# Attention: value groups held over to the next unit, and the next unit's tails turned one step earlier

## What was changed

The pairs i = 0 and 1 have both their value groups computed two steps later, as before. Of pair i = 2 the second group is held over one step more, and so is that of pair i = 3: the single tile's step now has one value group, the next unit's first step two (the second of pair 2 and the first of pair 3), its second step two (the second of pair 3 and the single tile's). The single tile has a buffer of its own for its turned probabilities (`pf`). The next unit's tails are turned in the fourth pair's step, into other PSUM columns, and copied there by VectorE; the single tile's scores wait for those copies.

```diff
--- before.py
+++ after.py
@@ -44,6 +44,8 @@
 TAIL = SEQ - 4 * P
 QR, KR, TR = 0, 4, 8
 FULL = MID
+HELD = FULL - 2
+EARLY = FULL - 1
 STEPS = MID + 1
 US = 2 * STEPS
 UT = 2 * QT
@@ -178,6 +180,7 @@
             ex = [sb(f"ex{i}", [P, SEQ]) for i in range(2)]
             pr = [sb(f"pr{i}", [P, 2 * SEQ]) for i in range(2)]
             pt = [sb(f"pt{i}", [P, 9, P]) for i in range(2)]
+            pf = sb("pf", [P, 9, P])
             ov = [sb(f"ov{i}", [P, QT, DH + 1]) for i in range(2)]
             den = [sb(f"den{i}", [P, QT]) for i in range(2)]
             rec = [sb(f"rec{i}", [P, QT]) for i in range(2)]
@@ -318,6 +321,10 @@
 
             return front[:, n % 2:n % 2 + 2, :]
 
+        def tail_of(n, c):
+
+            return near(n)[:, OFF:OFF + HALF] if c else front[:, 2 * (n % 2), 4 * HALF:5 * HALF]
+
         def by_halves(a, n):
 
             return a[:, :, 0:n * HALF].rearrange("p c (k m) -> p c k m", m=HALF)
@@ -353,6 +360,10 @@
         def sides(j):
 
             return (0, SEQ) if j % 2 == 0 else (SEQ, 0)
+
+        def pt_of(j):
+
+            return pf if j % STEPS == FULL else pt[j % STEPS % 2]
 
         def own_blocks(j, t):
 
@@ -570,6 +581,7 @@
                 u = 2 * h + bp
                 wait(sp, s_tk, u + 1)
                 wait(sp, s_tt, u + 1)
+                wait(sp, s_tq, u + 1)
                 if not last:
                     load_qk(h + 1, bp)
                 if not (last and bp == 1):
@@ -876,24 +888,34 @@
             pe.wait_ge(s_t0, 32)
             prep(front[:, 1, :], 0, TR, 1).then_inc(s_tt, 1)
 
+            def groups_of(j):
+
+                b = j // STEPS
+                lo0, lo1 = ([(kb, 6 * a + kb) for kb in range(4)] + [(8, 6 * a + 4)] for a in range(2))
+                hi0, hi1 = ([(8, 6 * a + 5)] + [(4 + kb, 6 * a + kb) for kb in range(4)] for a in range(2))
+                if j % STEPS == FULL:
+                    return [(lo0, lo1)]
+                return [(lo0, lo0), (hi1, hi1)] if j % 2 == 0 else [(hi0, hi0), (lo1, lo1)]
+
+            def value_group(j, c, to, slot):
+
+                halves = groups_of(j)[c]
+                for n in range(5):
+                    for half in range(2):
+                        lo = half * HALF
+                        p, v = halves[half][n]
+                        last = pe.matmul(ob(to, slot, lo, lo + HALF), pt_of(j)[:, p, half_at(p, lo):half_at(p, lo) + HALF], vv[j // STEPS][:, v, :],
+                                         start=n == 0, stop=n == 4)
+                return last
+
             def values(j, to):
 
-                bp, i, _ = at(j)
-                lo0, lo1 = ([(kb, 6 * b + kb) for kb in range(4)] + [(8, 6 * b + 4)] for b in range(2))
-                hi0, hi1 = ([(8, 6 * b + 5)] + [(4 + kb, 6 * b + kb) for kb in range(4)] for b in range(2))
-                if i == FULL:
-                    groups = [(0, (lo0, lo1))]
-                elif j % 2 == 0:
-                    groups = [(0, (lo0, lo0)), (1, (hi1, hi1))]
-                else:
-                    groups = [(0, (hi0, hi0)), (1, (lo1, lo1))]
-                for c, halves in groups:
-                    for n in range(5):
-                        for half in range(2):
-                            lo = half * HALF
-                            p, v = halves[half][n]
-                            last = pe.matmul(ob(to, c, lo, lo + HALF), pt[j % 2][:, p, half_at(p, lo):half_at(p, lo) + HALF], vv[bp][:, v, :],
-                                             start=n == 0, stop=n == 4)
+                i = j % STEPS
+                if i > HELD:
+                    value_group(j - 1, 1, to, 1)
+                last = value_group(j, 0, to, 0)
+                if i < HELD:
+                    last = value_group(j, 1, to, 1)
                 return last
 
             def scores(h, j, zero_h, last):
@@ -951,13 +973,18 @@
                     last = pe.transpose(blk(n, c), pr[j % 2][half_of(c), 4 * P:5 * P], ident[half_of(c), half_of(c)])
                 last.then_inc(s_tc, 1)
 
-            def prep_halves(to, at_col, bp, first, n):
+            def prep_halves(to, bp, first, n):
 
                 for t in range(n):
                     for c in range(2):
                         rs = half_of(c)
-                        last = pe.transpose(to[:, c, at_col + t * HALF:at_col + (t + 1) * HALF], raw[bp][rs, first + t, :], ident[rs, rs])
+                        last = pe.transpose(to[:, c, t * HALF:(t + 1) * HALF], raw[bp][rs, first + t, :], ident[rs, rs])
                 return last
+
+            def turn_tails(bp, n, c):
+
+                rs = half_of(c)
+                return pe.transpose(tail_of(n, c), raw[bp][rs, TR, :], ident[rs, rs])
 
             def turn_keys(bp, n):
 
@@ -986,6 +1013,8 @@
                     if not (zero_h and bp == 0):
                         pe.wait_ge(s_td, u + 1)
 
+                if i == FULL and not last_unit(last, bp):
+                    wait(pe, s_td, u + 2)
                 if not (zero_h and j < 2):
                     wait(pe, s_ea, n - 1)
                 if zero_h and j == 1:
@@ -997,9 +1026,7 @@
                 if i == FULL and not last_unit(last, bp):
                     wait(pe, s_raw[1 - bp], 64 * (h + 1))
                     wait(pe, s_prob, done - 1)
-                    prep_halves(fetched(j), 0, 1 - bp, QR, 4).then_inc(s_tq, 1)
-                    wait(pe, s_rt[1 - bp], 64 * (h + 1))
-                    prep_halves(fetched(j), 4 * HALF, 1 - bp, TR, 1).then_inc(s_tt, 1)
+                    prep_halves(fetched(j), 1 - bp, QR, 4).then_inc(s_tq, 1)
 
                 if not (zero_h and j < 1):
                     if zero_h and j == 1:
@@ -1009,11 +1036,16 @@
                         if i == 1 and not last_unit(last, bp):
                             wait(pe, s_kd, u + 2)
                     wait(pe, s_prob, done if i == 0 else done - 1)
+                    if i == EARLY and not last_unit(last, bp):
+                        wait(pe, s_rt[1 - bp], 64 * (h + 1))
+                        turn_tails(1 - bp, j + 1, 0)
                     if i == 0:
                         turn_shared((j - 1) % US, j + 1)
                     turn_blocks((j - 1) % US, 0, j + 1).then_inc(s_tb, 1)
                     if i != 0:
                         wait(pe, s_prob, done)
+                        if i == EARLY and not last_unit(last, bp):
+                            turn_tails(1 - bp, j + 1, 1).then_inc(s_tt, 1)
                         turn_shared((j - 1) % US, j + 1)
                         turn_blocks((j - 1) % US, 1, j + 1).then_inc(s_ta, 1)
                 if i == 0 and not last_unit(last, bp) and not (zero_h and j == 0):
@@ -1415,27 +1447,28 @@
 
             def pair_blocks(j, n):
 
-                act.copy(pt[j % 2][:, 8, :].rearrange("p (c m) -> p c m", c=2), blks(n)).then_inc(s_blk, 1)
+                act.copy(pt_of(j)[:, 8, :].rearrange("p (c m) -> p c m", c=2), blks(n)).then_inc(s_blk, 1)
 
             def outputs(h, j, src):
 
                 bp, i, _ = at(j)
                 if i == 0 and not (isinstance(h, int) and h == 0):
                     act.wait_ge(s_norm, 3 * (2 * h + bp - 1))
-                if i == FULL:
-                    act.copy(ov[bp][:, MID, :], ob(src, 0)).then_inc(s_ov, 1)
+                if i == HELD:
+                    act.copy(ov[bp][:, i, :], ob(src, 0)).then_inc(s_ov, 1)
                 else:
-                    act.copy(ov[bp][:, i:i + STEPS + 1:STEPS, :], src[:, O0:O0 + 2 * (DH + 1)].rearrange("p (c d) -> p c d", c=2)).then_inc(s_ov, 1)
+                    step = STEPS if i < HELD else STEPS - 1
+                    act.copy(ov[bp][:, i:i + step + 1:step, :], src[:, O0:O0 + 2 * (DH + 1)].rearrange("p (c d) -> p c d", c=2)).then_inc(s_ov, 1)
 
             def evacuate(j, n, t):
 
                 to = own_turned(j, t)
-                return act.copy(pt[j % 2][:, to:to + 4, half_of(0)], in_blocks(turned(n, t, 0, to)))
+                return act.copy(pt_of(j)[:, to:to + 4, half_of(0)], in_blocks(turned(n, t, 0, to)))
 
             def evacuate_high(j):
 
                 k = 4 * tiles_in(j)
-                return act.copy(pt[j % 2][:, 0:k, half_of(1)], in_blocks(TURN[:, 0:k * HALF]))
+                return act.copy(pt_of(j)[:, 0:k, half_of(1)], in_blocks(TURN[:, 0:k * HALF]))
 
             def step(h, j, zero_h, last=False):
                 n = US * h + j
@@ -1447,7 +1480,7 @@
                 if not (zero_h and j < 3):
                     outputs(h if j >= 3 else h - 1, (j - 3) % US, near(j))
                 if i == FULL and not (last and bp == 1):
-                    act.wait_ge(s_tt, 2 * h + bp + 2)
+                    act.wait_ge(s_tq, 2 * h + bp + 2)
                     queries(1 - bp, j)
                 turning_keys = i == 0 and not (zero_h and j == 0) and not (last and bp == 1)
                 if not (zero_h and j < 1):
@@ -1736,7 +1769,7 @@
 
             def tails(bp, j):
 
```

(7 more changed lines are left out.)

## The program it belongs to

```python
scores = scale * np.matmul(q, k.transpose(0, 1, 3, 2))        # (4, 8, 576, 576), head size 64
thresh = np.max(scores, axis=-1, keepdims=True) - tau
scores = np.where(scores >= thresh, scores, -1000000000.0)
scores = scores - np.max(scores, axis=-1, keepdims=True)
attn = np.exp(scores)
attn = attn / (np.sum(attn, axis=-1, keepdims=True) + 1e-09)
x = np.matmul(attn, v)                                        # the attention's output
...
x = _moe_ref(x=x, **moe_kwargs)                               # 8 experts, one for each token
return _moe2_ref(x=x, **moe2_kwargs)                          # 4 experts, all for each token
```

## The kernel as it stood

| what | value |
|---|---|
| time, median of 3 runs | 1355.61 us (1354.79 to 1356.76) |
| profiled execution, its own time | 1354.95 us |
| its span | 1353.2 us |
| TensorE busy, whole span | 1338.0 us (99%) |
| VectorE, ScalarE, GpSimd busy | 978.6 us, 689.8 us, 181.5 us |
| 50 to 100 us: TensorE, VectorE, ScalarE busy | 49.06, 43.10, 43.40 us of 50 |
| 100 to 200 us: TensorE, VectorE, ScalarE busy | 98.23, 85.94, 87.25 us of 100 |
| granted TensorE clock, 50 to 200 us | 1.00 |

### Its profile

The page is one execution under the profiler, slowest core; times in us unless marked ns, Lnnn a source line. Parts: engine busy times, 40 slices in busy tenths (PEclk is TensorE's granted clock), DMA queues, the critical chain, the costliest instruction groups (busy, mean ns, idle before and its releaser), DMA issues.

```text
span 1353.2 us, 30119 instructions
## 1 busy us (share of the span) xinstructions
PE 1338.0 (99%) x11096; PEld 1173.0 (87%) x11096; DVE 978.6 (72%) x1483; ACT 689.8 (51%) x1273; POOL 181.5 (13%) x330
## 2 busy tenths in 40 slices
PE   8999999999999999999999999999999999999999
PEld 6777777778888888899899898989898989989897
DVE  7888888857777877898584848766575788475662
ACT  7888888846666666564241426233232444142330
POOL 3222222222222122511000000200000020000000
PEclk9999999989999999999999999999999999999999
DMA  4333333129988899823111121413121231122111
GB/s 98 78 74 72 72 72 72 35 68 364 314 280 276 278 301 302 290 79 110 63 63 62 62 82 59 160 44 119 42 88 62 78 110 63 62 63 77 46 63 47
DMA packets 170312, 160.72 MB, mean 119 GB/s; under 512 B 89824, under 2 KB 122944, under 8 KB 170240
## 3 DMA queue, kind: packets, MB, share of 16 engines
q1 hardware_dynamic: 163216, 140.65, 33.3%
q0 software_dynamic: 5824, 18.83, 3.9%
q10 hardware_dynamic: 1200, 0.26, 0.1%
HBM read 143.58 MB, written 16.12 MB: 118 GB/s over the span
## 4 chain that ended last, share of the span: by engine, by line
PE 94%; DVE 3%; ACT 1%; issue 1%; DMA 0%; POOL 0%; DVEq 0%; ACTq 0%; POOLq 0%
PE front L1327 6%; PE front L1326 6%; PE front L1325 6%; PE back L1255 6%; PE back L1257 6%; PE back L1256 6%; PE back L895 6%; PE front L1196 3%; PE front L1197 3%; PE front L1195 3%; PE back L1326 3%; PE back L1327 3%; PE back L1325 3%; PE front L922 3%; PE front L1257 2%; PE front L1255 2%
## 5 line engine op out<-in xcount | busy, mean ns | idle before, releaser
L1255 PE MATMUL back<-x2h,w1h 128*128 128x384 f32 x480 | 160.8, 335 | 0.2 <-DVE two L2093 0.2
L1257 PE MATMUL back<-x2h,w1l 128*128 128x384 f32 x480 | 160.6, 334 | 0.0
L1256 PE MATMUL back<-x2l,w1h 128*128 128x384 f32 x480 | 160.5, 334 | 0.0
L1327 PE MATMUL front<-dn_h,h2l 128*128 128x512 f32 x368 | 143.6, 390 | 0.0
L1326 PE MATMUL front<-dn_l,h2h 128*128 128x512 f32 x368 | 143.5, 390 | 0.0
L1325 PE MATMUL front<-dn_h,h2h 128*128 128x512 f32 x368 | 143.4, 390 | 0.0
L1653 ACT COPY one<-front 128x384 f32<-128x384 f32 x48 | 22.6, 470 | 206.8 <-PE front L1257 206.8
L850 POOL DMA_INDIRECT out<-rows,out_i x15 | 20.0, 1333 | 698.2 <-DVE rows L2085 696.3
L895 PE MATMUL back<-vv,pt 128*64 128x65 f32 x2860 | 100.8, 224 | 0.1
L1968 DVE TENSOR_TENSOR w1l<-w1r,w1h 128x1024 fp32r<-128x1024 f32 x84 | 97.5, 1216 | 0.0
L1588 ACT CAST w1h<-w1r 128x1024 fp32r<-128x1024 f32 x84 | 82.3, 1048 | 27.0 <-DVE w1r L1958 27.0
(11 more groups left out here) (321 smaller groups left out, 3682.1 us busy)
## 6 DMA issues: line engine op xcount, KB each, us to landing
early<-in_moe_w SPq DMA_DIRECT2D x64, 512.0 KB, 5.9
ring<-in_moe_w SPq DMA_DIRECT2D x64, 512.0 KB, 6.2
w1r<-in_moe_w SPq DMA_DIRECT2D x48, 512.0 KB, 3.7
dn_r<-in_moe_w SPq DMA_DIRECT2D x48, 512.0 KB, 5.3
tokens_x<-x_nat SPq DMA_DIRECT2D x16, 288.0 KB, 4.4
vv<-in_v SPq DMA_DIRECT2D x32, 128.0 KB, 2.3
raw<-in_k SPq DMA_DIRECT2D x30, 128.0 KB, 2.7
raw<-in_q SPq DMA_DIRECT2D x30, 128.0 KB, 2.6
```

Source lines behind the costliest of these rows:

```text
L1255: pe.matmul(to[:, 0:CH], w1h[:, w, kk, fs], x2h[:, x, kk, :], start=start and kk == 0, stop=False, skip_group_check=not start)
L1256: pe.matmul(to[:, 0:CH], w1h[:, w, kk, fs], x2l[:, x, kk, :], start=False, stop=False, skip_group_check=not start)
L1257: last = pe.matmul(to[:, 0:CH], w1l[:, w, kk, fs], x2h[:, x, kk, :], start=False, stop=kk == 1, skip_group_check=not start)
L1327: last = pe.matmul(to, h2l[:, f, ts], w2_block(dn_h, f), start=False, stop=n == KF - 1)
```

## Measured

The edit hardly moved the run time (+0.33%).

| | before | after |
|---|---|---|
| time, median | 1355.61 us (1354.79 to 1356.85, 7 runs) | 1359.82 us (1359.43 to 1363.64, 7 runs) |
| ratio, 95% interval | | 1.0033 [1.0023, 1.0043] |
| profiled execution: span | 1353.2 us | 1357.7 us |
| first matmul of the first line of the experts' stage | 317.3 us | 321.7 us |

What follows compares the result with a forecast made beforehand. TensorE, busy nearly all the time, was taken to bound the attention, with ScalarE's serial chain holding the step after the single tile's. 0.6 + 0.09 - 0.26 = 0.43 us a unit, 6.5 us over 15 boundaries: 1362.0 us, range 1354.5 to 1365.5.

Steps and rivals of the forecast that it cites:

- The shorter step wins nothing: Single tile's step 0.7 us shorter, but the next step's second part of the scores still waits for ScalarE's last copy.
- The second pair's step pays for the moved value group: Second step of the unit: the value group put there makes it 0.6 us longer.
- The third pair's step wins: Third pair's step: TensorE's wait before the second part of the scores is won back, 0.26 us a unit.
- The fourth pair's step pays for the tails: Fourth pair's step: two of the ten turns move in, making it 0.09 us longer.
- the risk on VectorE: VectorE's tails now stand before the fourth pair's products; taken to be hidden, with a small risk of more.
- The sum: Whole unit: 0.43 us longer, over 15 unit boundaries 6.5 us; slower at chance 0.68.
- The other side: Copy not binding, ScalarE's chain moves up, third step's wait goes: 16 times 0.26 us off, 1351.5 us; faster 0.17.

## Review

### Why the prediction was right

The measured 1359.82 us lie 2.2 us below the forecast of 1362.0 us, inside the range and on the forecast side. The change made the kernel slower, as forecast. The main cause is the one that was forecast, and it is less than the whole: TensorE's work was taken out of a step behind which TensorE has to wait anyway, and put into a step where it had no slack. A second cause, 0.19 us of the 0.28 us a unit by an experiment of its own, was missed.

**The shorter step wins nothing: right in the main.** The forecast was that the single tile's step gets 0.7 us shorter and that the next step (the first pair's) waits it away for ScalarE's last copy, 256 columns wide. Measured: 0.71 us shorter, 0.58 us back, and the second part of the next step's scores 4.18 us after the single tile's first matmul, where it had been 4.32 us (means over the two kinds of unit). One reading behind it was too strong: before the change this copy was only just early enough, and the scores started at the pace of a step without a wait, 0.76 us after the step began. It came to hold TensorE by the change. The 0.13 us that were kept of the 0.71 us fit that: the copy had had 0.15 us to spare in every other unit, and it came 0.05 us sooner. That the copy holds the changed kernel is shown by an experiment: with ScalarE's small copy put ahead of its 512-wide one, and nothing else changed, the unit went from 16.74 to 16.42 us and the kernel from 1359.82 to 1356.66 us. On the kernel before, the same reordering won nothing (16.53 for 16.46 us). ScalarE runs its operations in program order here: after the change the small copy began at 156.69 us, when the 512-wide one, begun at 156.22 us for 0.58 us, was nearly over. The Trainium skill, "TensorE: Matmul & The Clock Gate", section "Architectural detail: the array is 16× 32×32, not 1× 128×128", states that the queues of ScalarE and VectorE are strict FIFO. The trace agrees: with the program's order edited, the small copy began 0.25 us before the 512-wide one.

**The second pair's step pays for the moved value group: right.** Forecast 0.6 us, measured 0.63 us, and 0.58 us between the two kernels that both have the small copy first.

**The third pair's step wins: right, and mis-sized.** The forecast took its win from the waits of TensorE that the profile lists, 0.26 us a unit. Measured: 0.54 us. The listed idle time is less than was lost. Before the change the second part of the scores started 1.19 us after the step's start, against 0.75 us in steps without a wait, so 0.44 us were lost there, not 0.26; where the last 0.1 us comes from is not shown. That step before the change (start us, us, engine, line, operation; idle time before it and its releaser):

```profile
160.30 0.59 PE L922 MATMUL front<-kt,qt 64*128 64x384 f32 x1
...
161.49 0.40 PE L935 MATMUL front<-kt,qt 64*128 64x192 f32 x1 [0.27 <-ACT pt L1433]
```

**The fourth pair's step pays for the tails: mis-sized.** Forecast 0.09 us for two turns, measured 0.32 us. The prediction looked for the risk on VectorE, took it to be hidden, and put the new wait at nothing. The tail copies do end before TensorE is done with the step's values, at 169.39 us against 169.57 us, but only by 0.18 us. The cost came on TensorE itself: the single tile's scores got a second wait, placed ahead of the old one, and start 0.36 us after the tail copies end. With only the two waits swapped that became 0.15 us and the unit 16.54 instead of 16.74 us, in one execution; in the kernel that has the small copy first too, the swap again took the step from 3.57 to 3.37 us, and the kernel from 1356.66 to 1353.41 us. Tail copies that end sooner might have hidden the second wait as well; that was not tried. The Trainium skill, "Perfetto Trace Analysis", section "Identifying Dependency Chains", says that an instruction that waits on several engines may have further wait instructions put in front of it. In this kernel it is the program itself that puts waits ahead of the matmul, and no run here shows them one by one: the profile puts that gap down to "issue", waiting for nothing that it shows.

**The sum.** Forecast: 0.6 + 0.09 - 0.26 = 0.43 us a unit. By steps: -0.71 + 0.58 + 0.63 - 0.54 + 0.32 = 0.28 us. The two mis-sized terms pull against each other: the third pair's win was under-stated by 0.28 us, the fourth pair's cost by 0.23 us; the single tile's and the first pair's steps together won 0.13 us where nothing was forecast. That they nearly cancel is luck: with only one of the two terms right, the forecast would have been some 4 us lower or higher.

**The other side.** The case against the forecast was that the copy was merely early enough, that ScalarE's chain moves up with TensorE and that the kernel gets to 1351.5 us. Its first half held: the copy did not yet hold TensorE before the change. Its second half did not: against the single tile's first matmul the chain moved up by 0.05 us at most (the copy ends 4.05 us after the single tile's first matmul, where it had been 4.10 us). That the work which the change moves can be worth something was right, though: with both waits eased the kernel took 1353.41 us, ratio 0.9979 [0.9970, 0.9988], while the same reordering of ScalarE without the change made the kernel before slower, 1.0013 [1.0004, 1.0022].

The main cause, outright: the change costs 0.28 us in each unit because 0.58 of the 0.71 us that it takes out of the single tile's step are lost again in the next step, in front of ScalarE's 256-wide copy (0.32 us a unit comes back when that copy is put ahead of the 512-wide one), and because of a wait put first in TensorE's stream (0.19 us a unit comes back when it is put second). With both done, the kernel took 1353.41 us, 2.6 us less than the kernel before in the same runs.

### What to carry to other kernels

When work is moved out of a step of the busiest engine, measure from a fixed event of that engine to its next wait: if that event also releases the releaser's own chain, and the chain already fills that distance, the step will shrink and the distance will not. After balancing one engine, look again at the order of the operations on the one that releases it; an order that was free before may be what the new balance needs. And the idle time that the profile lists for a wait can be less than what the wait costs (here 0.26 us of at least 0.44 us): compare the start of the waiting instruction with the same instruction in a step that has no wait.

### What the runs showed that was not expected

The place of a wait in the instruction stream can cost time: 0.36 us from the end of the tail copies to the scores with the old wait behind the new one, 0.15 us with it in front, and 0.06 us in the second unit of the attention, whose waits compare with constants (the copy began at 35.15 us and took 0.21 us, the scores started at 35.42 us). In that unit, and with the waits swapped, TensorE was busy with the step's values until the scores started, so 0.15 and 0.06 us are set by those and not by the wait.

Taken alone, both parts of the change made the kernel slower (1.0012 and 1.0020), and so did the reordering of ScalarE (1.0013); the change with that reordering and with the waits swapped made it faster (0.9979).
